# Retention, routed experts and a gated FFN on one core: order of the output products, one earlier load of v, one smaller reciprocal

### Which function is being tuned?

```python
# attention: q, k, v are (4, 8, 768, 64)
gamma = 1.0 - 2.0 ** (-5.0 - np.arange(H))
for t in range(S):
    state = gamma * state + einsum('bhd,bhe->bhde', k[:, :, t], v[:, :, t])
    y[:, :, t] = einsum('bhd,bhde->bhe', q[:, :, t], state) / sqrt(D)
# experts: x = y as (3072, 512), E = 8, F = 1024
logits = x @ w_gate
e_idx = argmax(logits, axis=1)
probs = exp(logits - logits.max(-1)); probs /= probs.sum(-1) + 1e-09
gate_w = probs[arange(N), e_idx]
eom = 1.0 / (1.0 + exp(-(x @ w_output_gate)))
out[mask] = gate_w[mask] * eom[mask, e] * (maximum(x[mask] @ w1[e], 0.0) @ w2[e])   # for each e
# FFN: 3072 x 512, hidden 1536
xn = x / sqrt(mean(x * x, -1) + 1e-06) * rms_g
g = xn @ w_gate2
return (silu(g) * (xn @ w_val)) @ w_out
```

### Which lines change?

The load of v for the third unit is issued with its q and k, ahead of the waits of the first step, rather than behind the fourth unit's q and k. In the outputs of a unit, the products of the masked scores with v come first and open the PSUM accumulation; the wait for the state and the products with it come behind them and close it. In the gates, 1 + exp(-g) is multiplied with the one-hot choice and summed first, and the reciprocal is taken of the 24 sums per partition in place of the 192 values; the sum 1 + exp(-g) is capped at 3e38 by the same instruction that adds 1.

```diff
--- before.py
+++ after.py
@@ -51,6 +51,7 @@
 BLK = 4
 NBLK = UNITS // BLK
 RAW = 3
+LARGEST = 3.0e38
 EPS_RMS = 1e-6
 EPS_GATE = 1e-9
 
@@ -425,8 +426,7 @@
             for u in range(RAW):
                 load_q(u)
                 load_k(u)
-                if u < 2:
-                    load_v(u)
+                load_v(u)
 
             def step(u):
 
@@ -435,9 +435,8 @@
                     load_q(u + RAW)
                     sp.wait_ge(s["k_scaled"], u + 1)
                     load_k(u + RAW)
-                if u + 2 < UNITS:
-                    if u:
-                        sp.wait_ge(s["y_done"], u)
+                if u and u + 2 < UNITS:
+                    sp.wait_ge(s["y_done"], u)
                     load_v(u + 2)
                 for i in range(PRE_A):
                     if piece_step(i) == u:
@@ -514,22 +513,22 @@
                 pe.wait_ge(v_in[u % RAW], 16 * (u // RAW + 1))
                 if u:
                     pe.wait_ge(s["logits_done"], u)
+                for a in range(2):
+                    for r in range(2):
+                        for c in range(2):
+                            h = head_of(a, c, r)
+                            mm = pe.matmul(quad(Y0 + r)[HD * c:HD * (c + 1), a, :],
+                                           v_raw[:, u % RAW, h * HD:(h + 1) * HD], probs[:, u % 2, h, :],
+                                           start=(a == 0), stop=not carried, skip_group_check=True)
                 if carried:
                     pe.wait_ge(s["state_ready"], with_state(u))
                     for a in range(2):
                         for c in range(2):
                             for r in range(2):
                                 rows = slice(HD * r, HD * (r + 1))
-                                pe.matmul(quad(Y0 + r)[HD * c:HD * (c + 1), a, :],
-                                          state[rows, u % CHUNKS % 2, 2 * c + a, :], qT[rows, u % 2, 2 * c + a, :],
-                                          start=(a == 0), stop=False, skip_group_check=True)
-                for a in range(2):
-                    for r in range(2):
-                        for c in range(2):
-                            h = head_of(a, c, r)
-                            mm = pe.matmul(quad(Y0 + r)[HD * c:HD * (c + 1), a, :],
-                                           v_raw[:, u % RAW, h * HD:(h + 1) * HD], probs[:, u % 2, h, :],
-                                           start=(not carried and a == 0), stop=True, skip_group_check=True)
+                                mm = pe.matmul(quad(Y0 + r)[HD * c:HD * (c + 1), a, :],
+                                               state[rows, u % CHUNKS % 2, 2 * c + a, :], qT[rows, u % 2, 2 * c + a, :],
+                                               start=False, stop=True, skip_group_check=True)
                 mm.then_inc(s["y_done"], 1)
 
             def scores(u):
@@ -1303,10 +1302,10 @@
                 settle(v3.tensor_reduce(gsum[:], ez[:], X, ALU.add))
                 settle(v3.tensor_scalar(gsum[:], gsum[:], EPS_GATE, None, ALU.add))
                 settle(v3.reciprocal(gsum[:], gsum[:]))
-                settle(v3.tensor_scalar(eg[:], eg[:], 1.0, None, ALU.add))
-                settle(v3.reciprocal(eg[:], eg[:]))
+                settle(v3.tensor_scalar(eg[:], eg[:], 1.0, LARGEST, ALU.add, ALU.min))
                 settle(v3.tensor_tensor(eg[:], eg[:], onehot[:], ALU.mult))
                 settle(v3.tensor_reduce(chosen[:], eg[:], X, ALU.add))
+                settle(v3.reciprocal(chosen[:], chosen[:]))
                 also(v3.tensor_tensor(meta[:, :, 0], chosen[:], gsum[:], ALU.mult))
                 also(v3.tensor_tensor(order[:], onehot[:, 0:LEAD_UNITS, :],
                                       early_e[:, :].unsqueeze(1).to_broadcast([P, LEAD_UNITS, EXPERTS]), ALU.mult))
```

### What did one profiled run look like?

One profiled execution on the slowest core, in us unless ns is written; L12 is line 12 of the kernel. 1 busy time (PEld: TensorE's weight loads), 2 busy tenths in 40 slices (PEclk: granted clock), 3 DMA queues, 4 the chain that ended last, 5 costly groups with the idle time before them and its releaser, 6 DMA issues.

```text
span 1092.6 us, 20224 instructions
## 1 busy us (share of the span) xinstructions
PE 1078.5 (99%) x6195; PEld 895.1 (82%) x6196; DVE 454.7 (42%) x926; ACT 385.0 (35%) x619; POOL 186.5 (17%) x246
## 2 busy tenths in 40 slices
PE   7999999999999999999999999999999999999998
PEld 6888887888888888888888888888888888888887
DVE  4887766342414425333434232522433242333222
ACT  3554435443535555443232131322133131313112
POOL 3555514322321210000100300300030011001000
PEclk9999999999999999999999999999999999999999
DMA  9999635443445434433201210101020011101001
GB/s 221 256 254 266 168 128 203 153 116 125 125 116 189 167 115 137 147 105 112 70 6 34 78 38 2 65 12 38 0 77 21 17 38 38 38 0 39 1 1 38
DMA packets 114836, 102.57 MB, mean 94 GB/s; under 512 B 82112, under 2 KB 87648, under 8 KB 114784
## 3 DMA queue, kind: packets, MB, share of 16 engines
q1 hardware_dynamic: 99520, 67.12, 23.2%
q0 software_dynamic: 8832, 26.81, 7.4%
q10 hardware_dynamic: 6432, 7.96, 2.1%
HBM read 76.41 MB, written 20.22 MB: 88 GB/s over the span
## 4 chain that ended last, share of the span: by engine, by line
PE 94%; DVE 2%; DMA 1%; issue 1%; ACT 0%; SPq 0%; DVEq 0%; ACTq 0%; POOL 0%
PE bank L723 15%; PE bank L725 15%; PE bank L724 15%; PE banks L654 14%; PE bank L624 13%; PE banks L723 3%; PE banks L725 3%; PE banks L724 3%; PE banks L571 2%; PE banks L530 2%; PE bank L544 2%; PE bank L635 1%; PE banks L523 1%; PE banks L635 1%; PE bank L613 1%; PE bank L560 1%
## 5 line engine op out<-in xcount | busy, mean ns | idle before, releaser
L1424 DVE TENSOR_TENSOR gated<-bank,sig 128x512 f32<-128x512 f32 (+1 forms) x78 | 50.7, 649 | 312.3 <-ACT sig L1033 309.2
L1033 ACT ACTIVATE sig<-bank 128x512 f32<-128x512 f32 x72 | 43.1, 598 | 319.9 <-PE bank L725 306.7
L723 PE MATMUL bank<-xh,w1h 128*128 128x512 f32 x384 | 149.4, 389 | 0.0
L724 PE MATMUL bank<-xl,w1h 128*128 128x512 f32 x384 | 149.4, 389 | 0.0
L725 PE MATMUL bank<-xh,w1l 128*128 128x512 f32 x384 | 149.4, 389 | 0.0
L1042 ACT ACTIVATE hh<-prod 128x512 fp32r<-128x512 f32 (+1 forms) x78 | 46.7, 599 | 110.6 <-DVE prod L1432 106.1
L725 PEld LDWEIGHTS bank<-xh,w1l 128*128 128x128 f32 x384 | 72.1, 188 | 15.0
L724 PEld LDWEIGHTS bank<-xl,w1h 128*128 128x128 f32 x384 | 72.1, 188 | 15.0
L723 PEld LDWEIGHTS bank<-xh,w1h 128*128 128x128 f32 x384 | 72.1, 188 | 14.9
L1640 POOL DMA_INDIRECT out_rows<-x_out,cur_idx x10 | 10.1, 1010 | 407.9 <-ACT x_out L1049 318.7
L1438 DVE TENSOR_TENSOR hl<-prod,hh 128x512 fp32r<-128x512 f32 (+1 forms) x78 | 50.8, 651 | 51.5 <-ACT hh L1042 50.1
(11 more groups left out here) (241 smaller groups left out, 2073.0 us busy)
## 6 DMA issues: line engine op xcount, KB each, us to landing
stage<-in_moe_w SPq DMA_DIRECT2D x64, 512.0 KB
expert_rows<-tile_o ACTq DMA_DIRECT2D x29, 256.0 KB
q_raw<-in_q SPq DMA_DIRECT2D x24, 256.0 KB
k_raw<-in_k SPq DMA_DIRECT2D x24, 256.0 KB, 6.5
v_raw<-in_v SPq DMA_DIRECT2D x24, 256.0 KB
stage<-stage SPq DMA_DIRECT2D x80, 64.0 KB, 2.0
stage<-in_moe_w_out SPq DMA_DIRECT2D x6, 512.0 KB
stage<-in_moe_w_gate SPq DMA_DIRECT2D x5, 512.0 KB
```

The lines of the kernel that those rows point to most:

```text
L723: pe.matmul(out_ap, lh, rh, start=first, stop=False, skip_group_check=True)
L724: pe.matmul(out_ap, lh, rl, start=False, stop=False, skip_group_check=True)
L1033: nc.scalar.activation(sig[:], bank[GV[f % 2][0]][:, :], ACT.Sigmoid).then_inc(s["sig_done"], 1)
L1424: v3.tensor_tensor(gated[:, part], bank[GV[f % 2][0]][:, part], sig[:, part], ALU.mult)\
```

### How long did it take before?

| | before |
|---|---|
| time, median of 3 runs | 1095.88 us |
| lowest and highest | 1095.04 and 1097.04 us |
| time of the profiled execution | 1094.34 us |
| span of its profile | 1092.6 us |
| TensorE products busy | 1078.5 us (99%) |
| TensorE weight loads busy | 895.1 us (82%) |
| VectorE busy | 454.7 us (42%) |
| ScalarE busy | 385.0 us (35%) |
| GpSimd busy | 186.5 us (17%) |
| chain of waits: share of TensorE | 94% |
| granted TensorE clock | 1.0 |

### Did it help?

The edit hardly moved the run time (-0.36%).

| | before | after |
|---|---|---|
| time, median of 7 runs | 1096.41 us | 1092.04 us |
| time of the profiled execution | 1094.34 us | 1091.72 us |
| span of its profile | 1092.6 us | 1090.1 us |

The ratio of the times is 0.9964, with a 95% interval of 0.9954 to 0.9974: 3.9 us faster (0.0036 x 1096), within 2.9 and 5.0 us. One of the changed kernel's seven runs took 5796.02 us, for a reason that isn't known; the ratio is taken without it, and the other six have a median of 1091.88 us. The two profiled executions differ by less, 2.6 us.

A forecast was written before the change was run, and what follows sets the result against it. The prediction took TensorE, busy for 99% of the span, as the limit where the change acts. From 1095.9 us it took 1.2 us for v and 0.7 us for the gate, giving 1094.0 us, range 1092.0 to 1096.2.

The forecast's parts named there:

- The new order: Output products of a unit, scores with v now before state with q: groups take 0.60 and 1.02 us, swap counted zero.
- The strongest rival that the forecast named: 64-row state products put last change seam overlap: 0.15 us lost in each of 20 carried units, 1097.0 us; no own chance.
- The earlier load of v: Third unit's state sums: v issued some 2.6 us sooner removes about 1.3 us of TensorE's wait, 1.2 us kept.
- The smaller reciprocal: Gates on VectorE: reciprocal of 24 elements, not 192, gains about 1.0 us; TensorE's whole 0.74 us wait for hidl goes.
- The waits for the logits: Ahead of both groups of output products: the 1.9 us TensorE spends waiting for the logits stay.
- The state is there when it is asked for: Output products: a unit's state was copied before its scores were masked, so the new order has no state wait to hide.

### Why the range held while the main cause was missed

The measured time, 1092.04 us against 1096.41 us before (ratio 0.9964, 0.9954 to 0.9974), lies 0.04 us inside the forecast range of 1092.0 to 1096.2 us. The forecast of 1094.0 us counted 1.9 us, and 3.9 us came. That the range held is luck: the part that gave the most had been counted at nothing, and from the 1095.88 us with which the forecast began, the ratio gives 1091.9 us (1090.8 to 1093.0), just outside the range. The forecast had also held a time within 0.2% of before for likelier (0.50) than one over 0.2% faster (0.41), and 0.36% came.

The main cause, the largest of the three parts, is the order of the output products. With that order alone the kernel was 2.3 us faster (ratio 0.9979, 0.9970 to 0.9988); with it undone and all else kept, only 1.6 us remained. In the old order TensorE went from the state sums (a part of the array of 128 rows by 64 columns) to the state with q (64 by 64), to the scores with v (128 by 64), to the ranks (128 by 128): three changes of shape. In the new order there are two. Each costs about 0.15 us: a unit with a carried state took 5.51 us with three, 5.37 us with two and 5.68 us with four, when each group was cut in half and the halves alternated. That last kernel was 0.26% slower than before (0.17 to 0.36%). Putting the semaphore wait for the state back ahead of both groups left the gain whole (ratio 0.9965), so it isn't the waits.

- **The new order, counted at nothing: the step that failed worst.** The forecast took the groups' times of 0.60 and 1.02 us from start to start and counted zero for swapping them. The times were right (0.60 and 1.03 us), but a time from start to start holds the seam behind the group (the passage to the next one), and the seams change with the order. Twenty carried units at 0.14 us are worth up to 2.8 us. The strongest rival that the forecast named looked at the right place, the seams of the products with 64 rows, but had the sign wrong, a loss of 0.15 us a unit in place of a gain; that the size fits is luck, as no row stood behind it. It was the old order that had the state group inside, between two groups of one shape. The profile before had it to be read: a unit without a state took 4.77 us there and one with a state 5.51 us, 0.74 us more, while the state group took 0.60 us from its start to that of the next group. The missing 0.14 us is the extra seam: the state sums took 0.61 us in place of 0.51 us, the scores 1.03 us in place of 0.98 us. In the new order a unit with a state is just 0.60 us longer than one without (5.37 against 4.77 us).
- **The earlier load of v, counted at 1.2 us: mis-sized, 0.3 us measured.** With the load moved alone the kernel took 0.9997 of the time before (0.9987 to 1.0006), from 1.4 us faster to 0.7 us slower, so 1.2 us isn't ruled out by the time. The wait of 1.33 us in the third unit did go, and TensorE was 1.38 us ahead at the fourth. The step that failed is that the units behind would keep nearly all of it: later units waited 0.70 and 0.82 us for their own v, and by 50 us TensorE was 0.4 us behind. The wait was also priced from one profile. In two other kernels that left this load where it was, it was 0.33 and 0.71 us. Why later waits came stays open. The queue of these loads was nearly full, with a share of 95% of the DMA engines' time from 14 to 60 us before the change, but with v and the gate changed together no unit waited for v, and TensorE was 0.6 us ahead at 50 us.
- **The smaller reciprocal, counted at 0.7 us: right.** 1.35 us became 0.30 us, the wait of 0.74 us for hidl was gone in every kernel that had the small reciprocal and stood in every one that hadn't, and alone it gave 0.9991 (0.9982 to 1.0000), 1.0 us, with an interval that just reaches zero.
- **The waits for the logits, counted as unchanged: nearly right.** They were 1.9 us before, 1.5 us in the changed kernel and 2.0 us with the order alone, there in seven waits in place of five; two new waits of 0.26 and 0.16 us are a small part of what the order gave back.
- **The state is there when it is asked for: right.** Moving its wait made no difference.

The three parts alone, 2.3, 0.3 and 1.0 us, give 3.6 us of the 3.9 us; each is uncertain by about 1 us.

What stays open: whether a change in rows costs the same as one in columns alone, and why a change costs what it does. And the 0.9 us longest wait for hid in the one profile of the changed kernel was not in the profile of the kernel that differs only in the place of a wait; why it arose there wasn't tried.

### What carries over to other kernels?

On a saturated TensorE, list the rows-by-columns shape of each group of products in program order and count the changes; put groups of one shape side by side. The seam shows in no list of waits, only in the starts of one group and the next, so compare whole periods, here of units with and without the group. Look at a wait for a load in more than one profile before pricing it: the wait for v in the third unit was 0.33, 0.71 and 1.33 us in three kernels that didn't move its load, and removing it gave 0.3 us, not told from nothing.

### What did the runs show of the hardware?

A change in the part of the array in use cost 0.14 to 0.155 us of TensorE at the full clock (granted 1.0) with fp32 operands: 0.14 us from the periods of 5.51 and 5.37 us, 0.155 us from 5.68 and 5.37 us. At the seam behind the state sums the first weight load started with the first product where the shape changed (both at 56.48 us); where the shape stayed it started 0.06 us ahead (54.76 and 54.82 us). The row on an unchanged shape is the one by which the Trainium skill, TensorE: Matmul & The Clock Gate, section The mechanism, can be checked: it says that a weight load aimed at the background buffer is pulled ahead of products in flight. The trace agrees in the 0.06 us; which buffer the load was aimed at no row shows. A fourth semaphore wait, already satisfied, at the same seam cost nothing that shows (0.52 us from the state sums to the next group with three and with four waits). Before the change TensorE waited for v for 1.33 us in the third unit, and for 0.33 and 0.71 us in two other kernels with the same loads, so such a wait isn't a constant of the kernel.
